# First expert rows: one semaphore per clearing, and rows requested between the first expert's weight chunks

**Trace summary.** One profiled execution on the slowest core, in us unless ns is written; L12 is line 12 of the kernel. 1 busy time (PEld: TensorE's weight loads), 2 busy tenths in 40 slices (PEclk: granted clock), 3 DMA queues, 4 the chain that ended last, 5 costly groups with the idle time before them and its releaser, 6 DMA issues.

```text
span 620.1 us, 10275 instructions
## 1 busy us (share of the span) xinstructions
PE 592.4 (96%) x3086; PEld 499.3 (81%) x3087; DVE 345.5 (56%) x920; ACT 250.5 (40%) x551; POOL 125.1 (20%) x150
## 2 busy tenths in 40 slices
PE   4799999989998999999899999999999999999997
PEld 3799998877877888888667878888888888888885
DVE  4788769857873655623275964554533443533333
ACT  3488766644432353412023633334323333233331
POOL 5565545500730100100100224001400000200000
PEclk9999999979999999999999999999999999999999
DMA  6877633777438443721052530000100000100001
GB/s 154 160 154 162 145 82 73 235 260 290 162 132 319 152 137 120 279 68 34 33 204 75 200 133 1 0 2 0 69 1 1 1 0 1 69 0 2 0 1 68
DMA packets 59304, 61.68 MB, mean 99 GB/s; under 512 B 42688, under 2 KB 42816, under 8 KB 58240
## 3 DMA queue, kind: packets, MB, share of 16 engines
q1 hardware_dynamic: 54384, 47.21, 26.0%
q0 software_dynamic: 3440, 11.32, 4.8%
q10 hardware_dynamic: 1440, 2.64, 1.5%
HBM read 48.27 MB, written 12.89 MB: 99 GB/s over the span
## 4 chain that ended last, share of the span: by engine, by line
PE 82%; DVE 5%; DMA 4%; issue 4%; ACT 2%; POOL 2%; SPq 1%; DVEq 0%; ACTq 0%; POOLq 0%
PE bank L2123 20%; PE bank L2136 20%; PE bank L1956 12%; PE bank L1931 10%; PE bank L1794 3%; DMA x_all<-sorted_x 2%; PE bank L1803 1%; ACT arena L746 1%; PE bank L2143 1%; PE bank L2030 1%; PE bank L1835 1%; DMA sorted_x<-zero_row,small 1%; PE bank L1943 1%; PE bank L2033 1%; PE bank L1919 1%
## 5 line engine op out<-in xcount | busy, mean ns | idle before, releaser
L2123 PE MATMUL bank<-parts 128*128 128x512 f32 x576 | 140.1, 392 | 1.3 <-DVE parts L1461 1.3
L2136 PE MATMUL bank<-parts 128*128 128x512 f32 x576 | 138.2, 389 | 0.0
L2123 PEld LDWEIGHTS bank<-parts 128*128 128x128 f32 x576 | 107.3, 188 | 24.2 <-DVE parts L1461 1.6
L2136 PEld LDWEIGHTS bank<-parts 128*128 128x128 f32 x576 | 108.1, 188 | 22.4
L1461 DVE TENSOR_TENSOR parts<-arena,parts 128x512 fp32r<-128x512 f32 (+1 forms) x108 | 78.5, 758 | 75.0 <-ACT parts L924 73.6
L1931 PE MATMUL bank<-parts 128*128 128x512 f32 x312 | 77.4, 404 | 1.1 <-DVE parts L1461 1.1
L1956 PE MATMUL bank<-parts 128*128 128x512 f32 x312 | 74.5, 394 | 2.4 <-DVE parts L1461 2.0
L1931 PEld LDWEIGHTS bank<-parts 128*128 128x128 f32 x312 | 59.4, 194 | 13.6 <-issue 1.6
L1956 PEld LDWEIGHTS bank<-parts 128*128 128x128 f32 x312 | 57.6, 188 | 14.9 <-issue 2.4
L924 ACT ACTIVATE parts<-arena 128x512 fp32r<-128x512 f32 x48 | 30.3, 630 | 82.9 <-PE bank L2136 82.9
L1738 DVE SCALAR_TENSOR_TENSOR parts<-bank,parts 128x512 fp32r<-128x512 f32 x48 | 33.2, 691 | 47.8 <-ACT parts L960 47.7
(11 more groups left out here) (241 smaller groups left out, 748.8 us busy)
## 6 DMA issues: line engine op xcount, KB each, us to landing
mid<-in_moe_w SPq DMA_DIRECT2D x16, 512.0 KB, 5.8
arena<-in_moe_w SPq DMA_DIRECT2D x16, 512.0 KB, 7.1
arena<-in_moe_w_ch SPq DMA_DIRECT2D x2, 2048.0 KB, 7.6
arena<-in_moe_w_ch SPq DMA_DIRECT2D x4, 1024.0 KB, 9.2
arena<-in_k SPq DMA_DIRECT2D x16, 192.0 KB, 3.2
arena<-in_q SPq DMA_DIRECT2D x16, 192.0 KB, 4.0
mid<-in_v SPq DMA_DIRECT2D x16, 192.0 KB
x_all<-folded_y SPq DMA_DIRECT2D x6, 512.0 KB, 7.1
```

The lines of the kernel that those rows point to most:

```text
L2123: last = pe.matmul(bank[2 + f % 2][:, 0:GN], w[:, f % 2, r], x[:, par, c, :], start=(c == 0 and w is m1_hi and x is cT_hi), stop=(c == DC ...
L2136: last = pe.matmul(bank[4 + t][:, :], x[:, f % 2, r], w[:, f % 2, :], start=(f == 0 and x is g_hi and w is m2_hi), stop=(f == MC - 1 and w ...
```

**Old kernel.**

| what | value |
|---|---|
| median of three runs | 627.22 us |
| the profiled execution's own time | 621.92 us |
| its span | 620.1 us |
| PE (matmul) busy | 592.4 us, 96% |
| DVE busy | 345.5 us, 56% |
| ACT busy | 250.5 us, 40% |
| POOL busy | 125.1 us, 20% |
| chain that ended last | PE 82%, DVE 5%, DMA 4%, issue 4% |
| granted TensorE clock, 40 slices | 0.9 or more in all but one: 0.7 in the slice from 124 to 139.5 us |

**Reference program.**

```python
# attention: 2 batches, 8 heads, 768 tokens, 64 wide
k_sum = k.reshape(B, H, nb, 32, D).max(axis=3)
v_sum = v.reshape(B, H, nb, 32, D).mean(axis=3)
mask_l = np.abs(pos[:, None] - pos[None, :]) < 16
scores_all = concat([where(mask_l, scale * q @ k.T, -1e9), scale * q @ k_sum.T + log(32)])
attn = softmax(scores_all) @ concat([v, v_sum])

# experts: x (2, 768, 512), E = 8, w1[e] 512x1024, w2[e] 1024x512
for b in range(B):
    prev_e = -1
    for s in range(S):
        fresh_e = argmax(logits[b, s])
        e = fresh_e if s == 0 or local_gate[b, s] < 0.5 else prev_e
        prev_e = e
        out[b, s] = softmax(logits[b, s])[e] * (relu(x[b, s] @ w1[e]) @ w2[e])

# mixing
u = x + real(fft(fft(x, axis=1), axis=2))
out = u + relu(layernorm(u) @ w_ch1) @ w_ch2
```

**Modification.** The four clearings of round 0 no longer share one semaphore: each has its own, and the row fetch of expert tile n waits for clearing n alone. The four row numbers are read into registers ahead. SyncE asks for two of the four w1 chunks (512 KB each) before it waits for the scatters, then for rows 0, chunk 2, rows 1, chunk 3, rows 2 and rows 3. GpSimd waits for all four semaphores where it waited for the one. Beside that, `zero_set` is folded into `v_cleared`, and the signal `middle_ok` with TensorE's wait for it, and the unused `rows_set`, are dropped.

```diff
             sp.wait_ge(table_ok, 1)
             e = expert(0)
+            at = [first_row(n) for n in range(ROUND)]
             sp.wait_ge(vsum_ok, PAIRS)
-            for c in range(DC):
+            for c in range(2):
                 load_w1(e, c, w1_first[c])
             sp.wait_ge(scattered[0], 16 * ST)
-            sp.wait_ge(zeroed[0], 16 * ROUND)
             for n in range(ROUND):
-                load_rows(n, xs_first[n])
+                sp.wait_ge(zeroed_first[n], 16)
+                sp.dma_start(xs(n), sorted_x[bass.ds(at[n] * P, P), :]).then_inc(xs_first[n], 16)
+                if n < DC - 2:
+                    load_w1(e, 2 + n, w1_first[2 + n])
             sp.wait_ge(qk_ps, 3 * PAIRS)
...
-                                            in_=zero_row, in_offset=None).then_inc(zeroed[r], 16)
+                                            in_=zero_row, in_offset=None).then_inc(zeroed_rest if r else zeroed_first[j], 16)
...
             store(0)
-            pool.wait_ge(zeroed[0], 16 * ROUND)
+            for signal in zeroed_first:
+                pool.wait_ge(signal, 16)
             scatter(1, range(ST, ST + 3))
...
-            pool.memset(zero_row, 0.0).then_inc(zero_set, 1)
+            pool.memset(zero_row, 0.0).then_inc(v_cleared, 1)
...
-                dve.wait_ge(zero_set, 1)
+                dve.wait_ge(v_cleared, 3)
...
-                pe.wait_ge(middle_ok, B)
```

More of the change, by code:

```diff
@@ L344, in pair_of @@
             return [sem(f"{name}{i}") for i in range(n)]
-        ident_in, consts_in, tables_in, zero_set, cleared, v_cleared, k_in, q_in = sems("ident_in consts_in tables_in zero_set cleared v_cleared k_in q_in")
+        ident_in, consts_in, tables_in, cleared, v_cleared, k_in, q_in = sems("ident_in consts_in tables_in cleared v_cleared k_in q_in")
         v_in = pair_of("v_in")
@@ L354, in build @@
         code_ok, code_ps, front_ok, run_ok, back_ps, oh_ok, counts_ps, gate_ok, counts_in = sems("code_ok code_ps front_ok run_ok back_ps oh_ok counts_ps gate_ok counts_in")
-        pos_ok, table_ok, rows_set = sems("pos_ok table_ok rows_set")
+        pos_ok, table_ok = sems("pos_ok table_ok")
         w1_first, w2_first = pair_of("w1_first", DC), pair_of("w2_first", DC)
         scattered, xs_first = pair_of("scattered"), pair_of("xs_first", ROUND)
-        zeroed = pair_of("zeroed")
+        zeroed_first, zeroed_rest = pair_of("zeroed_first", ROUND), sem("zeroed_rest")
         xs_in, zeros_ok, meta_in, meta_ok, y_out, y_free, w1_in, w2_in = sems("xs_in zeros_ok meta_in meta_ok y_out y_free w1_in w2_in")
@@ L363, in build @@
         summed, less_ok, even_ok, row_ok, odd_ok = sems("summed less_ok even_ok row_ok odd_ok")
-        sum_halved, middle_ok, row_halved, row_ps, row_sb, sums_ok, mean_ps = sems("sum_halved middle_ok row_halved row_ps row_sb sums_ok mean_ps")
+        sum_halved, row_halved, row_ps, row_sb, sums_ok, mean_ps = sems("sum_halved row_halved row_ps row_sb sums_ok mean_ps")
         yc_ps, z_ps, ys_ps, yc_sb, z_sb, ys_sb = sems("yc_ps z_ps ys_ps yc_sb z_sb ys_sb")
@@ L491, in expert, with first_row @@
                 return sp.value_load(table_i[0:1, bass.ds(T_EXP + n, 1)], min_val=0, max_val=E - 1)
+            def first_row(n):
+                return sp.value_load(table_i[0:1, T_ROW + n:T_ROW + n + 1], min_val=0, max_val=E * REGION - 1)
             def load_rows(n, signal):
-                row = sp.value_load(table_i[0:1, T_ROW + n:T_ROW + n + 1], min_val=0, max_val=E * REGION - 1)
+                row = first_row(n)
                 sp.dma_start(xs(n), sorted_x[bass.ds(row * P, P), :]).then_inc(signal, 16)
@@ L522, in _ @@
             sp.wait_ge(scattered[1], 16 * ST)
-            sp.wait_ge(zeroed[1], 16 * E)
+            sp.wait_ge(zeroed_rest, 16 * E)
             load_rows(ROUND, xs_in)
@@ L1616, in fold_odd @@
                 if c == 0:
-                    dve.tensor_tensor(row_middle[:, b:b + 1], x[0:1, P:P + 1], x[0:1, HD + P:HD + P + 1], ALU.add).then_inc(middle_ok, 1)
+                    dve.tensor_tensor(row_middle[:, b:b + 1], x[0:1, P:P + 1], x[0:1, HD + P:HD + P + 1], ALU.add)
             def fold_rows():
```

**Estimate beforehand.** TensorE was taken as the limit except for one hole before the first expert rows. Standing 2.2 plus slow clock 2.4 and 2 made 6.6 us, less 0.5 for small waits, giving 621.2 us, range 617.5 to 626.5.

**Outcome.** New time over old: 0.9971, so close to no change.

| | before | after |
|---|---|---|
| median | 626.63 us (624.66 to 629.17, 20 runs) | 625.12 us (623.55 to 626.62, 18 runs) |
| ratio to before | 1 | 0.9971, 95% interval 0.9959 to 0.9983 |
| profiled execution, its span | 621.92 us, 620.1 us | 625.15 us, 623.0 us |

The change saves 0.3%, about 1.8 us by the ratio (the medians are 1.5 us apart), where 6 us, 1.0% of the 627.22, was forecast. Two further executions of the kernel after took 634 us at a lower clock; the comparison leaves them out.

The account below looks back on a forecast made before the run.

Parts of the forecast that it names:

- TensorE stands still in the window from 128.8 to 131.1 us: Before the first expert rows: TensorE 0.07 us busy of 2.30, costing 2.2 us of standing, with half clock behind it.
- the term of 6.6 us: At the first expert rows: 2.2 us standing plus 2.4 and 2 us lost to the slow clock.
- the w2 loads behind the rows included: Rest of the stage after the first rows: it moves up with them, so most gain lasts; no size of its own.
- Holds back 1 MB of weights while the clearings land: During round 0's clearings: DMA engines are full at 304 GB/s, so delaying 1 MB of weights is worth about 3 us.
- the folded semaphores: Semaphore folding in the change: claimed, together with the dropped wait, to be worth nothing.
- The price of the slow clock: First layer: 18 matmuls take 6.91 us instead of 4.5, costing 2.4 us; 2 us more lost between 131.1 and their start.
- The side rival: First layer: chunk 2 or 3 lands late, opening a 2 to 3 us hole with slow clock, about 629 us; no separate chance.

Follow-up runs that it names:

- second profile of before: The kernel before run again with no edit, for another profile: 626.68 us, ratio 0.9995 (0.9968 to 1.0022), profile span 625.2 us.
- third profile of before: The kernel before run once more with no edit, one execution for its profile: 628.39 us, span 626.5 us.

**Why the prediction was wrong.**

It said that the change closes a hole of 2.2 us at the turn of the first expert rows, and with it a stretch at half clock worth 4.4 us more, 6.6 in all, of which 6 would last: 621.2 us, range 617.5 to 626.5. Measured against before in the same runs it saved 0.3% (ratio 0.9971, 0.9959 to 0.9983), about 1.8 us, for a median of 625.12. The direction and the range held, the size did not; that the direction held is luck, since the gain came by another path than the one reckoned with.

**The step that failed: "TensorE stands still in the window from 128.8 to 131.1 us", taken as what before usually does.** It was read from one profile, and that execution was an exception. It took 621.92 us, below all 20 timed runs of the same kernel (624.66 to 629.17). Two more profiles of the unchanged kernel have no hole: TensorE is 2.30 us busy of 2.30 in that window, at full clock. In them, as in both profiles of the kernel after, VectorE or ScalarE stands 2.6 us at about 114 us and 2 to 3 us at about 121 us on what TensorE has made, and TensorE comes to the rows some 4.4 us later than in the odd profile. By then the rows asked for the old way have just landed, at about 132.9 us. (After the change they land at about 129.5: asked for at 123.72 us, 5.8 us under way. Nobody wants them before 133.) There was no hole left to close, so the term of 6.6 us was nearly nothing.

**The main cause of the measured gain is one that the forecast named only in passing ("the w2 loads behind the rows included"): the first expert's w2 lands earlier.** While SyncE waits for the fourth clearing, the DMA engines idle (share 0.06 between 128.8 and 131.1 us; after the change 1.05). Sending rows sooner fills that gap and clears a megabyte out of w2's way. In the second profile of before, ScalarE waited 3.4 us for w2 and TensorE, two steps behind, 1.6 us; after the change, 0.3 and 0.3. From the start of tile 0's first layer to that of tile 1's TensorE took 10.15 us before and 8.50 after, 1.65 us less; the third profile of before had 9.00, which leaves 0.5 us, so the gain there varies from one execution to the next. With w2 held back until it landed late again (first used at 140.72 us), the gain was gone: ratio 1.0008 (0.9991 to 1.0026). Held back less, so that it still landed in time (used at 137.35 us), the gain stayed: 0.9955 (0.9924 to 0.9985). So it is the landing and not the request that counts. The first of these two overshoots: w2 came 0.9 us later than before the change and brought a stretch of low clock, so the pair shows the mechanism and not its exact share of the 1.8 us. The forecast gave this path no term of its own.

**"Holds back 1 MB of weights while the clearings land", worth about 3 us in the forecast:** nothing measurable. With the separate semaphores but all of w1 asked for first, the ratio was 0.9974 (0.9955 to 0.9993), the whole gain; with the new order alone it was 0.9997 (0.9979 to 1.0015). The semaphore for each clearing, with the row numbers read ahead, does the work. The two were not parted from each other, nor from the folded semaphores, which the forecast put at nothing.

**The price of the slow clock was about right.** With half of w2 put ahead of the rows in the kernel before, the rows came 0.64 us late, the clock was 0.50 for about 10 us behind it, the 18 matmuls of the first layer took 7.13 us where the kernel after has 4.38 (2.7 us; the forecast had 2.4), and the kernel took 1.0050 of before. What was wrong was that the usual execution pays it. A slip without effect on the sum: the forecast has the slow clock end at about 139.7 us, but the mean of 0.57 between 139 and 141 us that it read puts the end at about 140.7. The Trainium skill (TensorE: Matmul & The Clock Gate, section on HAM oscillation) says that a wait for a DMA between bursts of matmuls can leave the next burst throttled. This trace agrees, with 10.10 us of busy TensorE at 0.50, though the wait was only 0.64 us, behind short matmuls.

**The side rival,** chunks 2 or 3 landing late in the first layer for about 629 us, did not come: the 18 matmuls of that layer took 4.38 us, as at full clock without a wait.

The warning stood in the table of before: a profiled execution of 621.92 us beside a median of 627.22, 5.3 us apart, with a range that did not reach down to it. Those microseconds were, net of the hole, stalls that the profile did not contain: at 114 and 121 us, just ahead of where the change acts, and at 171 us.

**What to carry to other kernels.**

Compare the profiled execution's own time with the timed runs before building on it. If it lies outside their range, the idle time in it need not be the idle time you are paid for, and a second profile of the unchanged kernel is worth more than any reading of the first. When a request moves up in a queue, look for the gain at the last transfer behind it as well as at its own consumer, and ask when that transfer lands. A train of background DMAs that nobody urgently needs may be worth slowing down.

**What the runs showed of the hardware.**

A train of GpSimd's indirect DMAs can hold back the engines that wait on TensorE, and TensorE itself. In all profiles but those of the first execution of before and of the kernel with one such DMA at a time, VectorE or ScalarE stood 2 to 6 us (once 10) on matmuls that were done by their modelled ends, mostly while or just after four or more of these DMAs went out 1.27 us apart. In the stall at 171 us TensorE's own matmuls came one at a time, with about 1 us idle before each for no releaser shown (2.9 us in all in the second profile of before). With one at a time no such wait was left, with the first train pushed back the stall moved with it, and with two at a time in the second batch the stall at 171 us was gone and the kernel took 0.9904 of before (0.9872 to 0.9935). By which path the train does it stays open. It is not enough alone either: the first profile of before has the same trains and no such stall, and another train, of eight clearings from about 153 us, brings no such wait in most profiles: only with w2 held back slightly did VectorE stand 2.7 and ScalarE 3.4 us in it (to 166.1 and 167.6 us), and with the first train pushed back ScalarE 2.7 us.

Transfers asked for by different engines slow one another. In the first profile of before, the two of GpSimd's clearings sent between 119 and 124 us took 8.0 us to land (median), while packets on SyncE's queue took 85.0% of the 16 DMA engines' time; the seven sent between 152 and 165 us took 3.0 us, with SyncE's queue at 9.3%. The Trainium skill (Trainium Kernel Development and Optimization, Key Constraints) says that DMAs of SyncE, ScalarE and GpSimd run on the same 16 DMA engines and interleave. The trace agrees for SyncE and GpSimd, with these landing times. On one queue it is alike: with the row fetches out of the way, w2, asked for at 134.02 us, was used at 137.35; behind four row fetches that SyncE had sent from 130.30 us on, w2, asked for at 134.13 us, was used at 139.79.
